# Reordered operand preparation and high-part-first product passes in a three-stage fp32 kernel

**Profile.** One profiled execution on the slowest core, in us unless ns is written; L12 is line 12 of the kernel. 1 busy time (PEld: TensorE's weight loads), 2 busy tenths in 40 slices (PEclk: granted clock), 3 DMA queues, 4 the chain that ended last, 5 costly groups with the idle time before them and its releaser, 6 DMA issues.

```text
span 424.4 us, 8147 instructions
## 1 busy us (share of the span) xinstructions
PE 403.9 (95%) x2761; PEld 371.0 (87%) x2761; DVE 230.7 (54%) x455; ACT 162.2 (38%) x300; POOL 122.5 (29%) x111
## 2 busy tenths in 40 slices
PE   9989899999999999999999799997999999999972
PEld 7988899999999999999999755686998898898972
DVE  7586854523533453254467647799445863483510
ACT  5645123233222323222243145287455555283510
POOL 2678910550361044000000201613113312321120
PEclk9899999999999999999999999999999999999986
DMA  7993300420330042400107377499974294101111
GB/s 237 332 280 104 99 30 17 141 72 19 99 100 19 18 139 78 138 31 2 37 2 255 98 220 250 141 385 328 326 243 154 68 338 160 39 29 44 39 24 37
DMA packets 32631, 54.87 MB, mean 129 GB/s; under 512 B 3261, under 2 KB 20323, under 8 KB 32592
## 3 DMA queue, kind: packets, MB, share of 16 engines
q1 hardware_dynamic: 30288, 48.07, 35.3%
q0 software_dynamic: 2304, 6.30, 4.5%
HBM read 49.64 MB, written 5.51 MB: 130 GB/s over the span
## 4 chain that ended last, share of the span: by engine, by line
PE 85%; DVE 4%; SPq 3%; DMA 2%; issue 2%; POOL 2%; ACT 0%; DVEq 0%; POOLq 0%
PE bank L856 21%; PE bank L857 20%; PE bank L858 20%; PE bank L894 4%; PE bank L1216 3%; PE bank L1132 3%; PE bank L1109 2%; PE bank L868 2%; DMA arena<-in_k_t 2%; PE bank L885 2%; PE bank L981 2%; DVE parts L1336 1%; PE bank L876 1%; PE bank L1190 1%; PE bank L972 1%
## 5 line engine op out<-in xcount | busy, mean ns | idle before, releaser
L856 PE MATMUL bank<-xnT_hi,parts 128*128 128x256 f32 x216 | 64.1, 297 | 1.1 <-DVE parts L1377 0.9
L857 PE MATMUL bank<-xnT_lo,parts 128*128 128x256 f32 x216 | 61.0, 282 | 0.0
L858 PE MATMUL bank<-xnT_hi,parts 128*128 128x256 f32 x216 | 61.0, 282 | 0.0
L650 ACT ACTIVATE parts<-bank 128x512 fp32r<-128x512 f32 x36 | 21.5, 597 | 86.2 <-PE bank L858 86.2
L856 PE MATMUL bank<-parts 128*128 128x384 f32 x144 | 49.1, 341 | 1.4 <-DVE parts L1336 1.4
L1377 DVE SCALAR_TENSOR_TENSOR parts<-bank,parts 128x512 fp32r<-128x512 f32 x36 | 24.9, 691 | 43.8 <-ACT parts L650 43.7
L858 PE MATMUL bank<-parts 128*128 128x384 f32 x144 | 48.2, 335 | 0.0
L730 ACT ACTIVATE parts<-stage (+1 forms) x32 | 46.3, 1484 | 5.0 <-DMA stage<-in_w 4.6
L857 PE MATMUL bank<-parts 128*128 128x384 f32 x144 | 48.2, 335 | 0.0
L856 PE MATMUL bank<-parts,heT_lo 128*128 (+1 forms) x112 | 39.6, 354 | 4.9 <-issue 2.7
L1685 DVE TENSOR_TENSOR parts<-stage,parts x24 | 41.1, 1755 | 5.7 <-ACT parts L730 5.4
(11 more groups left out here) (239 smaller groups left out, 807.0 us busy)
## 6 DMA issues: line engine op xcount, KB each, us to landing
stage<-in_w SPq DMA_DIRECT2D x36, 768.0 KB, 7.2
stage<-in_w_ch SPq DMA_DIRECT2D x6, 768.0 KB, 9.7
arena<-in_k_t SPq DMA_DIRECT2D x12, 224.0 KB, 3.1
arena<-in_r_t SPq DMA_DIRECT2D x12, 224.0 KB, 2.9
arena<-in_k_rows SPq DMA_DIRECT2D x12, 192.0 KB, 2.9
arena<-in_v_rows SPq DMA_DIRECT2D x12, 192.0 KB, 3.4
x_rows<-stage SPq DMA_DIRECT2D x12, 192.0 KB, 1.9
arena<-in_r_rows SPq DMA_DIRECT2D x10, 192.0 KB, 2.6
```

What stands on the lines that cost most here:

```text
L650: act.activation(hT_hi[:, 2 * q:2 * q + 2, :].rearrange("p a t -> p (a t)"), bk[6 + q % 2][:], ACT.Relu).then_inc(h_hi_ready, 1)
L856: pe.matmul(out_, a_lo, b_hi, start=start, stop=False)
L857: pe.matmul(out_, a_hi, b_lo, start=False, stop=False)
L858: return pe.matmul(out_, a_hi, b_hi, start=False, stop=stop)
```

**Timings so far.**

| | before |
|---|---|
| time, median of 3 runs | 428.5 us (425.57 to 429.72) |
| time of the profiled execution | 426.36 us |
| its span, first to last instruction | 424.4 us |
| TensorE matmul (PE) busy | 403.9 us, 95% |
| DVE busy | 230.7 us, 54% |
| ACT busy | 162.2 us, 38% |
| POOL (GpSimd) busy | 122.5 us, 29% |
| mean granted TensorE clock | 0.981 of full speed |

**Task.**

```python
# attention: B 2, H 8, S 768, D 48
y[:, :, t] = einsum('bhd,bhde->bhe', r_t, state + einsum(u * k_t, v_t))
state = w * state + einsum('bhd,bhe->bhde', k_t, v_t)
# dense layer: x is (2, 768, 384), w_ch1 (384, 1536), w_ch2 (1536, 384)
xn = (x - mu) / sqrt(var + 1e-6) * g_ln
x = x + maximum(xn @ w_ch1, 0) @ w_ch2
# experts: w1 (8, 384, 1024), w2 (8, 1024, 384); e is a token's own argmax of x @ w_gate,
# or the previous token's e where sigmoid(x @ w_local) >= 0.5
out[b, s] = p[e] * (maximum(x[b, s] @ w1[e], 0) @ w2[e])
```

**Modification.** Products: in `hidden`, `hidden_e` and `rows_out_e` all passes that take only high parts come first, then the low rows, then the low weights, with a wait ahead of each of the three series for what it reads. `rows_out` keeps `three`. Preparation in the dense stage: DVE's `rest_of_piece` 2, 3 and 4 each move later in the first group, and GpSimd waits for all low weight pieces before `decays` of chunks 4 and 5. Routing: `residual(last, 0)` moves ahead of `rest_e(0, 1)`. Expert slots, on ACT and DVE: the first half of a coming expert is prepared at the start of slot s instead of at the end of slot s - 1, and the second half at the end of slot s instead of its start.

```diff
@@ -552,6 +552,8 @@
...
                 diagonal(2 * g + 3)
+                if g == 0:
+                    pool.wait_ge(lo_v, len(LO_V))
                 for c in (2 * g + 4, 2 * g + 5):
@@ -814,28 +816,26 @@
...
                     when(act, live, lambda: turned_rows(s + 2))
-                    read_name(s + 2)
+                if s + 1 < NSLOT:
+                    read_name(s + 1)
                 for half in range(2):
...
                                    ACT.Copy).then_inc(heT_hi_ready, 1)
-                if s == 0:
-                    prepare(name[1], range(EP))
-                else:
-                    prepare(name[s], range(EP, 2 * EP))
+                if s + 1 < NSLOT:
+                    prepare(name[s + 1], range(EP))
                 when(act, live, lambda: hidden_rows(s + 1))
...
                     round_e(1, EP + 1)
-                if s + 2 < NSLOT:
-                    prepare(name[s + 2], range(EP))
+                else:
+                    prepare(name[s], range(EP, 2 * EP))
...
             act.wait_ge(rt_v, RT_TABLES)
-            read_name(1)
             round_e(1, EP)
@@ -934,11 +934,16 @@
...
                     for half in range(2):
-                        f = 2 * q + half
+                        at = slice((2 * q + half) * P, (2 * q + half + 1) * P)
+                        acc = bk[6 + q % 2][:, half * GT:(half + 1) * GT]
                         for k in range(KD):
-                            mm = three(bk[6 + q % 2][:, half * GT:(half + 1) * GT],
-                                       (wd1_hi[:, k, f * P:(f + 1) * P], wd1_lo[:, k, f * P:(f + 1) * P]),
-                                       (xnT_hi[:, k, :], xnT_lo[:, k, :]), k == 0, k == KD - 1)
+                            pe.matmul(acc, wd1_hi[:, k, at], xnT_hi[:, k, :], start=k == 0, stop=False)
+                        for k in range(KD):
+                            pe.matmul(acc, wd1_lo[:, k, at], xnT_hi[:, k, :], start=False, stop=False)
+                        if q == 0 and half == 0:
+                            pe.wait_ge(xnT_ready, g * 2 + 2)
+                        for k in range(KD):
+                            mm = pe.matmul(acc, wd1_hi[:, k, at], xnT_lo[:, k, :], start=False, stop=k == KD - 1)
                         if mid and half == 0:
@@ -999,7 +1004,7 @@
...
                 after = NT - 2 if isinstance(g, int) and g >= NG - 2 else g * 2 + 4
-                pe.wait_ge(xnT_ready, g * 2 + 2)
+                pe.wait_ge(xnT_hi_ready, g * 2 + 2)
                 hidden(g, range(0, 1))
@@ -1190,20 +1195,24 @@
...
-            def both(b, at, n):
-                return e_cols(b, 0, at, n), e_cols(b, 1, at, n)
-
             def hidden_e(s, e, half):
...
                 if half == 0:
-                    pe.wait_ge(xgT_ready, s + 1)
-                pe.wait_ge(e_lo[0], e * EP + (half + 1))
+                    pe.wait_ge(xgT_hi_ready, s + 1)
+                pe.wait_ge(e_hi[0], e * EP + (half + 1))
                 if s >= 1:
...
                 u = slice(s % 2 * P, (s % 2 + 1) * P)
+                hi, lo = (lambda k, w=w: e_cols(b, w, half * F1 + k * 512, 512) for w in range(2))
                 for k in range(KD):
-                    mm = three(bk[2 + half][:], (xnT_hi[:, k, u], xnT_lo[:, k, u]),
-                               both(b, half * F1 + k * 512, 512), k == 0, k == KD - 1)
+                    pe.matmul(bk[2 + half][:], xnT_hi[:, k, u], hi(k), start=k == 0, stop=False)
+                if half == 0:
+                    pe.wait_ge(xgT_ready, s + 1)
+                for k in range(KD):
+                    pe.matmul(bk[2 + half][:], xnT_lo[:, k, u], hi(k), start=False, stop=False)
+                pe.wait_ge(e_lo[0], e * EP + (half + 1))
+                for k in range(KD):
+                    mm = pe.matmul(bk[2 + half][:], xnT_hi[:, k, u], lo(k), start=False, stop=k == KD - 1)
                 mm.then_inc(he_mm, 1)
@@ -1219,12 +1228,20 @@
...
                 pe.wait_ge(*((yo_ready, s) if s else (yoe_ready, NEARLY)))
+                hi, lo = (lambda f, w=w: e_cols(b, w, EP * F1 + f * DM, DM) for w in range(2))
+                for f in range(KF2):
+                    if f % 4 == 0:
+                        pe.wait_ge(heT_hi_ready, 2 * s + f // 4 + 1)
+                        pe.wait_ge(e_hi[1], e * EP + (f // 4 + 1))
+                    pe.matmul(bk[6][:, 0:DM], heT_hi[:, f, :], hi(f), start=f == 0, stop=False)
                 for f in range(KF2):
...
                         pe.wait_ge(heT_ready, 2 * s + f // 4 + 1)
+                    pe.matmul(bk[6][:, 0:DM], heT_lo[:, f, :], hi(f), start=False, stop=False)
+                for f in range(KF2):
+                    if f % 4 == 0:
                         pe.wait_ge(e_lo[1], e * EP + (f // 4 + 1))
-                    mm = three(bk[6][:, 0:DM], (heT_hi[:, f, :], heT_lo[:, f, :]),
-                               both(b, EP * F1 + f * DM, DM), f == 0, f == KF2 - 1)
+                    mm = pe.matmul(bk[6][:, 0:DM], heT_hi[:, f, :], lo(f), start=False, stop=f == KF2 - 1)
                 mm.then_inc(ye_mm, 1)
@@ -1442,28 +1459,29 @@
...
-            def of_chunk(c, u, ends):
-                if ends:
-                    new_state(c, u, bk[3])
-                rows_of(c, u, bk[4])
-
             def group(g, ends=True):
...
                 coefs(g * 2 + 2, 0)
-                if first:
-                    rest_of_piece(3)
                 hidden(g, range(1, 2))
...
                 hidden(g, range(2, 3))
-                of_chunk(g * 2 + 2, 0, ends)
+                if ends:
+                    new_state(g * 2 + 2, 0, bk[3])
+                if first:
+                    rest_of_piece(2)
+                rows_of(g * 2 + 2, 0, bk[4])
                 coefs(g * 2 + 3, 1)
...
                 if first:
+                    rest_of_piece(3)
+                hidden(g, range(4, 5))
+                if ends:
+                    new_state(g * 2 + 3, 1, bk[3])
+                rows_of(g * 2 + 3, 1, bk[4])
+                if first:
                     rest_of_piece(4)
-                hidden(g, range(4, 5))
-                of_chunk(g * 2 + 3, 1, ends)
                 means(g + 1)
@@ -1495,7 +1513,6 @@
...
             new_state(1, 1, bk[2])
-            rest_of_piece(2)
             group(0)
@@ -1553,6 +1570,7 @@
...
             rest_e(0, 0)
+            residual(last, 0)
             rt(dve.tensor_tensor(put_fe, take_fe, empty_e, ALU.add))
@@ -1565,7 +1583,6 @@
...
                                  of_chosen.unsqueeze(1).to_broadcast([P, T_EARLY, E]), ALU.mult))
-            residual(last, 0)
             rt(dve.tensor_reduce(mx[:, tiles], p_all[:, tiles, :], AX.X, ALU.add))
```

**Predicted.** TensorE, busy for 95% of the span, was taken as the bound, so only idle gaps and lost clock could be won. Terms 2.5 + 1.7 + 1.4 + 2.4 + 2.0 = 10.0 us took 428.5 to 418.5 us, range 415.0 to 422.5.

**Effect.** Run time went down by 3.4%.

The changed kernel takes 413.7 us (median of 4 runs, 412.14 to 414.32) against 428.06 us before (4 runs, 425.57 to 429.72): a ratio of 0.966, with a 95% interval of 0.961 to 0.972. That is 14.4 us. The forecast was 418.5 us, with a range of 415.0 to 422.5, so the direction was right and the gain was over two fifths larger than the 10.0 us that were summed. (The forecast started from 428.5 us, the median of three runs; a fourth run brought it to 428.06.)

The account below looks back on a forecast made before the run.

Parts of the forecast that it names:

- The 2.5 us gap in slot 1: Ahead of rows_out_e: heT_lo no longer waits behind an expert half, winning 2.5 us, plus about 1.7 us of lost clock.
- The last slot's wait for heT_lo: Last expert slot: TensorE's 2.1 us wait for heT_lo shrinks to the wait for heT_hi, counted as 1.4 us.
- The other slots: Expert slots besides slot 1 and the last: the forecast's sum has no gain for them.
- Routing, residual(last, 0) moved ahead of rest_e(0, 1): Routing stage: TensorE's 2.5 us wait goes, as the residual is done before TensorE asks; 2.4 us.
- First group: Dense stage: waits for low weight pieces (1.4) and low hidden rows (0.9), from DVE's order and GpSimd's work; 2.0 us counted.
- The slower side: Adjoining slots that change experts: second halves late for rows_out_e, gap and clock lost in three or four slots, about 433 us; slower 0.02.

**Why the prediction had the direction and missed the size.**

The main cause of the 14.4 us: TensorE no longer waits for what DVE makes late (the low parts of rows and weights, and the residual in the routing stage), and its clock no longer falls behind the waits in slot 1 and in the last slot. In the pair of profiled runs its idle time fell from 20.5 to 10.8 us and its busy time, for the same matmuls, from 403.9 to 399.5. By stages, 8.9 of 14.1 us come from the expert slots, 2.7 from routing and 2.4 from the start and the first dense group. With the new order of passes alone the kernel took 418.5 us; with the reordering alone 416.4.

The step that failed is the account of the expert slots outside slot 1: the last slot was priced as a wait alone, without the clock behind it, and the slots between at nothing. The runs showed 3.3 and 1.3 us there, where 1.4 and 0 were counted.

- *The 2.5 us gap in slot 1 goes, and 1.7 us of clock with it: 4.2 us.* Right: slot 1 fell from 13.87 to 9.56 us, 4.3 us. The reason given was also right. With useless matmuls filling that wait in the kernel before, the 24 passes behind it took 4.26 instead of 5.83 us, so the second part is the clock. Either half of the change does most of this: reordering alone 4.3 us, passes alone 3.0.
- *The last slot's wait for heT_lo shrinks to the wait for heT_hi: 1.4 us.* This is the larger part of what failed. The last two slots gained 3.3 us, all of it in the last. The wait did shrink as put, from 2.12 to 0.67 us, which is 1.45. But the passes behind it took 6.07 us before and 4.47 us after (398.08 to 402.55), 1.6 us of clock that the forecast counted in slot 1 and put at nothing here, though the clock bar of the page before ends in 8 and 6 tenths. 0.27 us more came after the last product, a stretch that took between 7.8 and 8.5 us in the traces, not in step with the edits. With useless matmuls in this wait, in the kernel before, the passes' busy time fell from 6.03 to 4.45 us and the slot gave back 1.24.
- *The other slots: nothing was counted.* This failed too. Slots 2 to 11 fell from 96.96 to 95.67 us, 1.3 us. Four of the ten had a pause ahead of `rows_out_e`, of about 0.26 us in three and 0.49 in one, for a heT_lo that DVE made right behind an expert half, as in slot 1. Of the longest, 0.26 us are in the list of waits, inside the row put down to "issue"; the three others show only in the distance of the slots, 9.83 us instead of 9.57. Only the passes cure them; with the reordering alone these slots took 97.61 us, more than before.
- *Routing, residual(last, 0) moved ahead of rest_e(0, 1): 2.4 us.* Slightly small: the wait of 2.5 us went and the stage fell by 2.74 us. With only the residual put back, the median rose by 4.3 us; in that kernel's trace the stage was 4.3 us longer, because the clock fell behind the wait as well (0.92 over the stage). The trace of before, on which the sum rested, happened to show this wait with the clock at 1.00; so it is luck that a price for the wait alone came near in this pair.
- *First group, 2.0 us.* About right, with an open size. In the pair of traces the group itself gained 3.3 us, with the two waits that were counted (1.4 and 0.9) and one of 0.8 for an operand of the attention that was not; the start-up ahead of it lost 0.8. But the group took 41.29 and 39.62 us in two traces of the same code before, 38.03 and 37.49 in two of the code after. With the old preparation there and all else changed the kernel took 416.5 us, 2.8 above; between traces with a start-up of the same length the whole order was worth 2.1 us. Most of that is GpSimd's wait: without it the last weight piece took 3.37 us on DVE instead of 1.75 and TensorE waited 1.39 us. The Trainium skill, "SBUF — State Buffer", section "SBUF: two separate sides", says that a VectorE instruction with two SBUF inputs and a GpSimd instruction that reads SBUF share one port pair, held for a whole instruction. By that rule one of the two should sit out the other, and the trace agrees: 3.37 against 1.75 us on DVE, 2.53 against 1.00 on GpSimd.
- *The slower side, expert halves that come too late for adjoining slots.* It did not happen: the changed kernel has no wait for an expert's low weights, and its slots 2 to 11 stand 9.57 us apart without a pause.

The terms as measured in the traces are 4.3 + 3.3 + 1.3 + 2.7 + 2.4 = 14.1 us (14.10 before rounding), against the forecast's 2.5 + 1.7, 1.4, 0, 2.4 and 2.0. Of the 4.1 us missed, 1.9 lie in the last slot and 1.3 in the short pauses. What stays open is how much of the rest belongs to the change, since the start-up alone differs by 3.1 us between two traces of the code before (26.06 and 29.20) and by 2.4 between two of the code after (26.88 and 29.24).

**What to carry to other kernels.**

Where a product is a sum of passes over high and low parts, run first all passes that need only the parts made first: the later parts then have about a third of the product's time (1.4 us here), and their maker's order matters less. Put work that nobody waits for yet, such as the next weights, behind the small piece that the busiest engine waits for. Price a wait of TensorE like the two of 2.1 and 2.5 us here twice, once as idle time and once by the rate of the passes behind it, in each place where it stands; where one trace shows full speed behind such a wait, another may not. Compare the distances of equal stages, since three of the four pauses of a quarter to half a microsecond are not in the list of waits. And before a stage's gain in one pair of traces is put down to a change, look how much the stage differs between traces of the same code.

**What the runs showed of the hardware.**

The granted clock behind the same wait was not the same in every execution. The wait of 2.5 us for the residual was followed by full speed in the traces of the kernel before, of the kernel with new passes alone, and of the changed kernel without GpSimd's wait (stage of 18.92 or 18.93 us). It was followed by about half speed in the traces of the kernel before with filled waits and of the changed kernel with the residual put back (20.48 and 20.47 us). Passes of 384 columns came 320 ns apart at the lower level and about 172 at the higher. In the last slot of the kernel before, a stretch wholly at the lower level reads as follows in the windows:

```profile
411.60:414.80 3.20, 3.20 (x12) 3.20 (x11) 0.00 (x0) 0.00 (x0) 1.00 (x1) 0.50 0.19 43
```

A granted clock of 0.50 is the lower of the two levels, 1.2 GHz. The Trainium skill, "TensorE: Matmul & The Clock Gate", section "What's actually happening", says that the clock gate was seen passing either half of the pulses (1.2 GHz) or all (2.4 GHz), never a share between. The trace agrees (0.50 here, 1.00 in the filled stretch).

The start-up has such a stretch of its own, in every trace, but its length differs. Between 10 and 25 us the mean granted clock was 0.89 before:

```profile
10.00:25.00 15.00, 14.83 (x123) 14.27 (x124) 10.60 (x24) 8.59 (x15) 9.52 (x9) 0.89 1.08 311
```

after the change it was 0.77:

```profile
10.00:25.00 15.00, 15.00 (x114) 14.54 (x113) 9.20 (x22) 7.77 (x14) 9.00 (x8) 0.77 1.07 314
```

and with the filled waits, whose code is that of before up to the slots, 0.66:

```profile
10.00:25.00 15.00, 14.82 (x96) 14.29 (x97) 7.55 (x19) 7.13 (x13) 10.11 (x9) 0.66 0.88 280
```

The lower this mean, the later TensorE reaches the scores of chunk 2: at 25.94 and 26.06 us in the two traces with 0.89, at 26.87 and 26.88 with 0.77, and at 29.20 to 29.67 in the four with 0.66. Executions of the same code are among them (26.06 and 29.20 us, 26.88 and 29.24), and this is a likely source of the scatter of 4 us between runs; that was not tested.
